# Residual of a delta-rule kernel: four 32-column weights in place of one 128-column weight

## The edit

A pair's product is split into four, each with 32 of the 128 token columns as weights, written to the 32 PSUM partitions of its quadrant; the columns of state stay 96. The generator yields once for a batch and no longer once for a pair, and the table of pieces says so: batch 3 is then one piece, behind the ninth product of step 17's first layer.

```diff
 PRODUCTS = {..., "kT": 4, "gram": 0.5,
-            "resid": PAIRS_B}
+            "resid": 1}
...
                     for a in range(PAIRS_B):
                         p = PAIRS_B * i + a
-                        last = nc.tensor.matmul(ps[:, a * 2 * D:(a + 1) * 2 * D], kq_t[:, p, 0, :], state[:, p, :],
-                                                start=True, stop=True)
-                        if a == PAIRS_B - 1:
-                            last.then_inc(slot_filled, 1)
-                        yield
+                        for quad in range(SUBS):
+                            rows = slice(SUB * quad, SUB * quad + SUB)
+                            last = nc.tensor.matmul(ps[rows, a * 2 * D:(a + 1) * 2 * D], kq_t[:, p, 0, rows], state[:, p, :],
+                                                    start=True, stop=True)
+                    last.then_inc(slot_filled, 1)
+                    yield
```

## The program it belongs to

```python
k_n = k / (np.linalg.norm(k, axis=-1, keepdims=True) + 1e-06)
for t in range(S):                       # S = 768, state is 48x48 for each head
    y[:, :, t] = np.einsum('bhd,bhde->bhe', q[:, :, t], state)
    v_old = np.einsum('bhde,bhd->bhe', state, kt)
    state = state + bt[:, :, :, None] * np.einsum('bhd,bhe->bhde', kt, vt - v_old)
x = y.transpose(0, 2, 1, 3).reshape(B * S, H * D)      # 3072 x 384
h = x @ w_in;  x = where(h > 0, h, exp(min(h, 0)) - 1) @ w_out
h = x @ w_in2; y = (h / (1 + exp(-1.702 * h))) @ w_out2
```

## The kernel as it stood

| | before |
|---|---|
| median of three runs | 1028.93 us |
| profiled execution, its own time | 1029.59 us |
| its span | 1027.9 us |
| granted TensorE clock, mean | 0.988 |
| TensorE busy (PE) | 987.7 us, 96% |
| weight loads (PEld) | 802.0 us, 78% |
| VectorE busy | 670.4 us, 65% |
| ScalarE busy | 450.0 us, 44% |
| residual products (L1038) | 160 records, 21.8 us |

### One profiled run, no edit

One profiled execution on the slowest core, in us unless ns is written; L12 is line 12 of the kernel. 1 busy time (PEld: TensorE's weight loads), 2 busy tenths in 40 slices (PEclk: granted clock), 3 DMA queues, 4 the chain that ended last, 5 costly groups with the idle time before them and its releaser, 6 DMA issues.

```text
span 1027.9 us, 23472 instructions
## 1 busy us (share of the span) xinstructions
PE 987.7 (96%) x9702; PEld 802.0 (78%) x9702; DVE 670.4 (65%) x1564; ACT 450.0 (44%) x672; POOL 68.3 (7%) x38
## 2 busy tenths in 40 slices
PE   5399999999999999999999999999999999999998
PEld 4376778788788878788878788878778888888887
DVE  6977799565587754678754668853669754444433
ACT  4144664653453543363543355353354354332422
POOL 6022000350000020000020000020000000000000
PEclk9699999999999999999999999999999999999999
DMA  9007576667665755866654957554756565476662
GB/s 294 31 4 233 188 273 240 222 222 215 204 195 153 200 156 125 247 180 173 185 156 124 262 158 197 164 163 146 193 170 189 167 182 156 128 227 189 195 192 70
DMA packets 79561, 184.18 MB, mean 179 GB/s; under 512 B 9056, under 2 KB 26464, under 8 KB 79456
## 3 DMA queue, kind: packets, MB, share of 16 engines
q1 hardware_dynamic: 79456, 182.68, 59.8%
HBM read 152.76 MB, written 29.88 MB: 178 GB/s over the span
## 4 chain that ended last, share of the span: by engine, by line
PE 84%; DVE 11%; ACT 2%; issue 2%; DMA 0%; ACTq 0%; DVEq 0%; SPq 0%
PE y_ps L1144 35%; PE h_ps L1125 35%; PE slot L1085 3%; PE slot L1054 2%; PE slot L960 2%; PE slot L1038 1%; PE y_ps L944 1%; DVE lanes L780 1%; PE slot L1064 1%; DVE inv_lane L786 1%; DVE g_sb L858 1%; DVE g_lo L874 1%; DVE w_hl L845 1%; PE slot L1029 1%; DVE gq L737 1%
## 5 line engine op out<-in xcount | busy, mean ns | idle before, releaser
L1144 PE MATMUL y_ps<-g_hi,w_hl 128*128 128x512 f32 x1152 | 366.1, 399 | 0.5 <-DVE g_lo L874 0.5
L1125 PE MATMUL h_ps<-x_hi,w_hl 128*128 128x512 f32 x1152 | 360.6, 397 | 4.6 <-DVE g_sb L863 1.9
L1125 PEld LDWEIGHTS h_ps<-x_hi,w_hl 128*128 128x128 f32 x1152 | 212.2, 188 | 52.1 <-issue 8.4
L646 ACT CAST g_hi<-g_sb 128x512 fp32r<-128x512 f32 x192 | 119.6, 623 | 301.9 <-DVE g_sb L858 149.8
L1144 PEld LDWEIGHTS y_ps<-g_hi,w_hl 128*128 128x128 f32 x1152 | 210.4, 188 | 47.2 <-issue 1.0
L1144 PE MATMUL y_ps<-g_lo,w_hl 128*128 128x512 f32 x576 | 225.5, 392 | 0.0
L1125 PE MATMUL h_ps<-x_lo,w_hl 128*128 128x512 f32 x576 | 222.7, 393 | 0.0
L874 DVE TENSOR_TENSOR g_lo<-g_sb,g_hi 128x512 fp32r<-128x512 f32 x192 | 135.0, 703 | 85.5 <-ACT g_hi L646 84.7
L863 DVE TENSOR_TENSOR g_sb<-h_ps,e_sb 128x512 f32<-128x512 f32 x96 | 66.1, 688 | 98.9 <-ACT e_sb L641 97.9
L1144 PEld LDWEIGHTS y_ps<-g_lo,w_hl 128*128 128x128 f32 x576 | 108.2, 188 | 23.9
L1125 PEld LDWEIGHTS h_ps<-x_lo,w_hl 128*128 128x128 f32 x576 | 108.3, 188 | 23.1
(11 more groups left out here) (132 smaller groups left out, 864.3 us busy)
## 6 DMA issues: line engine op xcount, KB each, us to landing
w_hl<-w_parts SPq DMA_DIRECT2D x320, 384.0 KB, 3.3
w_parts<-w_hl SPq DMA_DIRECT2D x32, 768.0 KB, 4.6
w_raw<-w_in SPq DMA_DIRECT2D x32, 192.0 KB, 2.5
w_raw<-w_out SPq DMA_DIRECT2D x32, 192.0 KB, 3.2
k_sb<-k_tok SPq DMA_DIRECT2D x6, 768.0 KB, 6.7
kq_t<-q_t SPq DMA_DIRECT2D x12, 384.0 KB, 6.5
v_sb<-v_tok SPq DMA_DIRECT2D x6, 768.0 KB, 7.7
y_out<-out_sb SPq DMA_DIRECT2D x18, 256.0 KB, 3.9
```

The source lines that it names most:

```text
L646: nc.scalar.copy(g_hi[:, g_buffer(s), :], g_sb[:]).then_inc(g_hi_ready, 1)
L1125: last = nc.tensor.matmul(h_ps[s % 2][:], w_hl[:, 0, ring, w, c * P:(c + 1) * P], x[:, m, c, :], start=(c, n) == order[0], stop=(c, n) == ...
L1144: last = nc.tensor.matmul(y_ps[c][:], w_hl[:, 1, ring, w, cols], g[:, g_buffer(s), :], start=f == 0 and n == 0, stop=f == FC - 1 and n == 2)
```

## Expected

The prediction took TensorE to bound this stretch, with no gaps between products from the second block on. Cheaper pairs against tile changes summed to +0.02 us per block, +0.1 us over five: 1029.0 us, range 1026.8 to 1031.0 us.

## Measured

Change in run time: +0.14%.

The changed kernel took 1030.31 us (median of 22 runs, 1029.71 to 1031.08) against 1028.93 us for the kernel before (22 runs, 1028.06 to 1029.73). The ratio is 1.0014 with a 95% interval of 1.0008 to 1.0021: about 1.4 us slower. That lies inside the predicted range of 1026.8 to 1031.0 us, and it is clear of the noise, because the whole interval lies above 1.

A forecast was written before the change was run, and what follows sets the result against it.

The forecast's parts named there:

- A pair in quadrants takes 0.165 us instead of 0.21 us: Residual products on TensorE: a pair with 96 columns takes 0.05 us less, 0.8 us a block over 16 pairs.
- The tile changes eat the gain: Residual pieces of a block: 0.12 us won on the first, 0.07 us lost on batch three, about 0.07 on four.
- The sum of +0.1 us over five blocks: Residual of all five blocks: +0.02 us per block, +0.1 us together, meaning no change; chance of the same 0.82.
- The way to slower that was named: Residual pieces: entry and exit cost twice as much, 0.35 us more for each of 15, 1034 us; slower had chance 0.08.

## Looking back

### Why the prediction was right, and which term it lacked

The forecast was "no change", 1029.0 us in a range of 1026.8 to 1031.0 us. The time after was 1030.31 us, 1.4 us over the kernel before (ratio 1.0014, 1.0008 to 1.0021). The main cause of this 1.4 us is one stop of TensorE for its own code, which the prediction's sum does not contain. In the traces 1.54 us were lost at this stop, and everything else from the first big product (512 columns) to the last came to -0.04 us. With 118 fulfilled waits put into an idle stretch of the first block, which move the code behind them and alter no product, the stop was gone and the changed kernel took 1029.09 us against 1029.10 us for the kernel before. Apart from the stop the change costs nothing that these runs can tell (ratio 1.0001, 0.9992 to 1.0010).

That the time stayed in the range is in part luck. One packet of code fell badly, and the range reached 2.0 us upwards; when the code of the kernel before was moved so that five fell badly, it lost 5.7 us.

**A pair in quadrants takes 0.165 us instead of 0.21 us: right.** The 64 records of the first piece (batches 0 and 1, eight pairs of heads) span 1.53 us, of which the last one's own duration is 0.25 us; 63 steps in 1.28 us make 0.163 us for the eight records of a pair. Taken from the outputs (128 columns) and the state update (48 columns), the price for 96 columns was good to 2%.

**The tile changes eat the gain: right.** Timed between the unchanged products on either side, the first piece of the second block went from 2.47 to 2.35 us, the second (batch 2) from 2.51 to 2.61 us, the third (batch 3) from 2.98 to 3.05 us; forecast were -0.12, +0.07 and +0.07 us. Three of the big products take 0.68 us when nothing stands between them. So 2.35 less 0.68 less 8 times 0.163 leaves 0.37 us for going into quadrants and out of them, and the second piece leaves the same 0.37 us (2.61 less seven products at 0.227 us less 4 times 0.163). The prediction had 0.35 us. The Trainium skill, "TensorEngine Tiling (Array Packing)", section "Key Properties", says that changing the tiling mode drains TensorE. The 0.32 us from a big product to the first quadrant product, against 0.23 us to a whole-weight product, fits this.

**The sum of +0.1 us over five blocks: its own terms held, one was missing.** Measured from products on either side, the second block's residual came to +0.05 us where +0.02 us was forecast; five such blocks would make 0.25 us. What was not in the sum is the size of the code. Each pair now takes 16 instructions instead of 4, 192 more for a block and 960 in all. TensorE's instructions arrive by DMA in packets of 256. In the traces of the two kernels the fetch of the next 256 starts from 3.9 us before to 5.4 us after the first of the present 256 starts, and not earlier. In the second block of the changed kernel one packet's worth lies wholly in the outputs and the state update behind them. TensorE ran through it in 2.58 us. The next packet started 1.83 us after the first of these instructions, took 0.96 us, and could be used 1.28 us later: 4.07 us, 1.49 us too late. The profile shows it as 1.28 us of idle time after 59 of 64 records, with "issue" as the releaser. The Trainium skill, "Runtime: NRT & Kernel Launch", section "Instruction fetch mechanics", says that code comes in blocks of 256 instructions while the ones before them run, and that crossing a block's bound is mostly hidden. The traces agree on the 256, and here the crossing was not hidden, by 1.28 us.

**Why only one stop, and why none before.** Products of 512 columns use up two instructions in 0.227 us, so 256 last 29 us. The outputs of two batches use 224 in 3.08 us and the state update behind them 128 in some 0.8 us. Only a packet that lies nearly whole in that stretch runs out too early. By the count of records from one state update to the next, the kernel before has 3,323 instructions in a block (3,319 in the first such stretch), a few short of 13 packets, which are 3,328. So the bounds fall at nearly the same place of every block, and that place was harmless: behind the first 100 us no packet lasted less than 5.59 us. With 192 more, 3,515, a block is about a quarter of a packet short of 14, so the bounds move by that much from block to block, and in the second block they fell badly. The proof runs in the other direction too: with the code of the kernel before moved by 133 fulfilled waits, its residual untouched, all five blocks were hit, TensorE stood still for 0.49 to 1.39 us in each, and the kernel took 1034.83 us instead of 1029.10 us.

**The way to slower that was named: the wrong one.** It held that the pieces pay their entry and exit twice over, 0.35 us more for each of 15 pieces, and 1034 us. They paid 0.37 us in all, near the 0.35 us of the sum.

### What to carry to other kernels

On an engine without slack, a change that splits products into smaller ones also lengthens the code and moves every later bound of the 256-instruction packets; where the engine runs through 256 instructions in less than about 4 us, count where the bounds fall (at the stops of these traces behind the first block, 3.3 to 4.2 us passed from the first of 256 instructions until the next packet could be used). A stop that the waits put down to "issue", in the middle of a row of equal instructions, is to be counted in records from another such stop: a distance that is a multiple of 256 points to code that came late, and moving the code by some waits in an idle stretch tests it. Before a small loss is put down to the products that were changed, measure it from the unchanged products on either side of them, and look for the place where the rest was lost.

### What was not expected of the hardware

A packet of TensorE's code took 0.89 to 1.21 us at the stops, and TensorE went on 1.24 to 1.51 us after its end, in ten stops of three executions (the changed kernel twice, and the kernel before with its code moved; at the start, and in or behind the state updates). The delay from the first instruction of one packet to the start of the fetch of the next was less even, 0.8 to 1.9 us at the stops in and behind the state updates; what sets it is open. With 2.58 us of work in a packet the stop came in both profiled executions of the changed kernel, while packets of 2.96 us passed without one, in its fifth block and in the third block of the changed kernel with its code moved. In the fourth block of that one a packet of 3.34 us, whose successor was fetched later, cost 0.13 us. So the work in a packet alone does not decide it.

It was not expected either that 133 fulfilled waits in an idle stretch make a kernel 5.7 us slower, by stops that lie 190 us and more behind them.
